# FFN and experts in one program, with two expert slots computed before the routing table is known

**Profile.** One profiled execution on the slowest core, in us unless ns is written; L12 is line 12 of the kernel. 1 busy time (PEld: TensorE's weight loads), 2 busy tenths in 40 slices (PEclk: granted clock), 3 DMA queues, 4 the chain that ended last, 5 costly groups with the idle time before them and its releaser, 6 DMA issues. The chain is left out here.

```text
span 817.2 us, 15691 instructions
## 1 busy us (share of the span) xinstructions
PE 734.1 (90%) x4201; PEld 606.5 (74%) x4202; DVE 463.8 (57%) x1137; ACT 382.5 (47%) x822; POOL 241.1 (30%) x241
## 2 busy tenths in 40 slices
PE   3899999999987999999999986299999989999982
PEld 2787787778775788888888874278888878887871
DVE  3878788787854676757575762634431156253313
ACT  3778777888860232322323421244532265444335
POOL 0756666575734222222222251000100001011002
PEclk9999999999998999999999997599999999999996
DMA  6554636454300030000000030756261158171600
GB/s 157 119 144 105 154 89 155 105 141 119 95 9 16 1 116 27 21 17 26 13 26 13 27 116 27 232 187 242 89 209 40 39 184 298 32 252 52 227 34 9
DMA packets 33955, 80.97 MB, mean 99 GB/s; under 512 B 4784, under 2 KB 8880, under 8 KB 33904
## 3 DMA queue, kind: packets, MB, share of 16 engines
q1 hardware_dynamic: 29808, 69.58, 29.0%
q0 software_dynamic: 3520, 9.74, 3.1%
q10 hardware_dynamic: 576, 1.06, 0.4%
HBM read 68.51 MB, written 13.69 MB: 101 GB/s over the span
## 5 line engine op out<-in xcount | busy, mean ns | idle before, releaser
L1318 POOL DMA_INDIRECT out<-moe_y,moe_token x25 | 29.2, 1167 | 274.0 <-ACT moe_y L1347 273.5
L374 DVE TENSOR_REDUCE att_neg_max<-att_s_ps 128x1 f32<-128x512 f32 (+3 forms) x112 | 58.0, 542 | 42.2 <-PE att_s_ps L479 21.5
L1404 DVE TENSOR_TENSOR moe_ht_lo<-moe_ht_ps,moe_ht_hi 128x1024 fp32r<-128x1024 f32 x25 | 30.6, 1223 | 87.8 <-ACT moe_ht_hi L1341 87.8
L293 ACT CAST att_pt_hi<-att_t_ps 128x512 fp32r<-128x512 f32 (+2 forms) x128 | 58.0, 479 | 47.9 <-PE att_t_ps L503 42.3
L1485 PE MATMUL moe_h_ps<-w_hi,moe_x_hi 128*128 x168 | 69.0, 411 | 4.8 <-DVE moe_x_lo L1400 2.2
L1517 PE MATMUL moe_y_ps<-w_hi,moe_ht_hi 128*128 x168 | 68.2, 406 | 2.2 <-DVE moe_ht_lo L1404 2.2
L381 DVE TENSOR_TENSOR att_pt_lo<-att_t_ps,att_pt_hi 128x512 fp32r<-128x512 f32 (+2 forms) x128 | 66.7, 541 | 1.8 <-ACT att_pt_hi L293 1.4
L1485 PE MATMUL moe_h_ps<-w_lo,moe_x_hi 128*128 x168 | 67.1, 399 | 0.0
L1485 PE MATMUL moe_h_ps<-w_hi,moe_x_lo 128*128 x168 | 67.0, 399 | 0.0
L1517 PE MATMUL moe_y_ps<-w_hi,moe_ht_lo 128*128 x168 | 66.3, 395 | 0.0
L1517 PE MATMUL moe_y_ps<-w_lo,moe_ht_hi 128*128 x168 | 66.3, 395 | 0.0
(11 more groups left out here) (235 smaller groups left out, 1937.8 us busy)
## 6 DMA issues: line engine op xcount, KB each, us to landing
w_raw<-in_w SPq DMA_DIRECT2D x64, 512.0 KB, 5.6
att_k_raw<-in_kT SPq DMA_DIRECT2D x32, 288.0 KB, 4.5
att_q_raw<-in_qT SPq DMA_DIRECT2D x32, 288.0 KB, 4.3
moe_x_row<-routed SPq DMA_DIRECT2D x25, 258.0 KB, 3.2
att_v_raw<-in_v SPq DMA_DIRECT2D x32, 160.0 KB, 2.8
att_w_raw<-in_w_in SPq DMA_DIRECT2D x8, 256.0 KB, 4.1
att_w_raw<-in_w_out SPq DMA_DIRECT2D x8, 256.0 KB, 3.7
routed<-ffn_padding SPq DMA_DIRECT2D x4, 258.0 KB, 4.1
```

The lines of the kernel that those rows point to most:

```text
L293: done = nc.scalar.copy(dst(pt_hi), src)
L374: done = v.tensor_reduce(neg_max[:, b, c:c + 1], score[u][:, c0:c0 + min(P * (i + 1), SEQ)], AX_X, ALU.max, negate=True)
L1318: g.indirect_dma_start(out, bass.IndirectOffsetOnAxis(ap=token[:, k:k + 1], axis=0), y[:, k % 2], None, bounds_check=TOKENS - 1, oob_is_er ...
L1404: v.tensor_tensor(ht_lo[:, :], ht_ps[:, :], ht_hi[:, :].bitcast(F32), ALU.subtract).then_inc(ht_lo_ready, 1)
```

**Starting point.**

| | before |
|---|---|
| time, median of 3 | 819.12 us |
| profiled execution, time / span | 819.02 us / 817.2 us |
| TensorE busy | 734.1 us (90%) |
| VectorE busy | 463.8 us (57%) |
| ScalarE busy | 382.5 us (47%) |
| GpSimd busy | 241.1 us (30%) |
| TensorE busy, tenths in 40 slices of the span | `3899999999987999999999986299999989999982` |
| granted TensorE clock, tenths in the same slices | `9999999999998999999999997599999999999996` |

**Task.**

```python
def _moe_ref(x, w_in, w_out, g_ln):               # x: 2304 x 512
    h = x @ w_in                                   # 512 x 1024
    ...
    solu = h * sm                                  # sm: softmax of h
    ln = (solu - mu) / np.sqrt(var + 1e-06) * g_ln
    return (ln @ w_out).astype(np.float32)         # 1024 x 512

def _moe2_ref(x, w_gate, w_output_gate, w1, w2):   # 8 experts
    logits = x @ w_gate
    e_idx = np.argmax(logits, axis=1)
    ...
    for e in range(E):
        mask = e_idx == e
        if not mask.any():
            continue
        h = np.maximum(x[mask] @ w1[e], 0.0)
        ye = h @ w2[e]
        out[mask] = gate_w[mask, None] * eom[mask, e, None] * ye
    return out.astype(np.float32)
```

**Patch.** FFN, routing and experts become one block. Token 0's expert (the first of the order) gets two early slots, which hold the first 256 rows of its region. These are complete once tiles 0 to 15 are scattered: where the region has fewer than 256 rows by then, the later rows go behind row 256, and the early padding, written ahead of the scatters (the first two tiles of every region), fills the hole. TensorE computes both early slots around the last gate, while VectorE makes the table. The split of w1 moves from the last FFN tiles to tiles 4 to 7, that of w2 from the experts' block to the last tile, and VectorE's second expert is known ahead of the table. The number of slots grows from 25 to 27, since `SPARE` goes from E - 1 to E + 1.

```diff
-SPARE = E - 1
+SPARE = E + 1
+UNROLL = 4
+EARLY = 2
...
         def _(sp):
             sp.dma_start(wg[:, :, :], w_gate).then_inc(loads, 16)
+            sp.wait_ge(consts, CONSTS)
+            for e in range(E):
+                for s in range(EARLY):
+                    sp.dma_start(routed[e * REGION + s * P:e * REGION + s * P + P, :], padding[:, :]).then_inc(ready, 16)
...
-            for c in W2_CHUNKS:
-                sp.wait_ge(raw_in[c], 16)
+
+            sp.wait_ge(x_lo_ready, TILES)
+            for half in (0, 1):
+                sp.wait_ge(scattered[half], 16 * FROZEN)
+            region = routed[0:E * REGION, :].rearrange("(e r) n -> e r n", r=REGION)
+            for s in range(EARLY):
+                sp.dma_start(x_row[:, s], region[bass.ds(e, 1), s * P:s * P + P, :].rearrange("e r n -> (e r) n")).then_inc(rows_in[s], 16)
             pad(sp, 0)
...
+            sp.wait_ge(tabled, SECOND_KNOWN)
+            nxt = sp.value_load(table[0:1, 5, 1:2], min_val=0, max_val=E - 1)
+            load_weights(0, nxt, (0, 1))
+            load_weights(0, nxt, W2_CHUNKS)
+            sp.wait_ge(tabled, TABLED)
+            load_weights(0, nxt, (2, 3))
...
-            with pool.Fori(1, TILES // 2 - 1) as t:
+            two_tiles(1)
+            two_tiles(2)
+            low_w1((0, 1))
+            two_tiles(3)
+            low_w1((2, 3))
+            with pool.Fori(4, TILES // 2 - 1) as t:
                 two_tiles(t)
-            low_w1((0, 1))
             scatter(TILES - 4, 0)
             invert_std(TILES - 1, 1)
-            low_w1((2, 3))
...
+                if last:
+                    act.wait_ge(h_ready, TILES)
+                    for c in W2_CHUNKS:
+                        act.wait_ge(raw_in[c], 16)
+                        nc.scalar.copy(w2_hi[:, 0, c % FIRST_W1, :], w_raw[:, c, :]).then_inc(high, 1)
...
+            x_high(0, 0)
             finish_row(TILES - 1, 1)
             gate_copy(TILES - 1, 1)
             gate_exp_steps(TILES - 1, 1)
+            relu(0)
+            x_high(1, 1)
+            h_high(0)
             pad(act, 1)
-            act.wait_ge(pads_stored[1], 16 * E // 2)
+            relu(1)
+            slot_scale(0, 0, first=True)
+            h_high(1)
+            act.wait_ge(tabled, ROWS_KNOWN)
+            act.wait_ge(padded, 16)
+            for half in (0, 1):
+                act.wait_ge(scattered[half], 16 * TILES // 2)
+                act.wait_ge(pads_stored[half], 16 * E // 2)
+            for s in range(EARLY, UNROLL):
+                r = act.value_load(table[0:1, 2, s:s + 1], min_val=0, max_val=DUMP)
+                act.dma_start(x_row[:, s], routed[bass.ds(r, P), :]).then_inc(rows_in[s], 16)
+            act.wait_ge(tabled, TABLED)
+            x_high(2, 0)
+            slot_scale(1, 1, first=True)
+            weight_highs(1, W1_CHUNKS)
+            relu(2)
+            x_high(3, 1)
+            weight_highs(1, W2_CHUNKS)
+            weight_highs(2, W1_CHUNKS)
...
+            for c in W2_CHUNKS:
+                dve.wait_ge(high, c + 1)
+                v.tensor_tensor(w2_lo[:, 0, c % FIRST_W1, :], w_raw[:, c, :], w2_hi[:, 0, c % FIRST_W1, :].bitcast(F32),
+                                ALU.subtract).then_inc(low, 1)
             gate_choice(TILES - 2, 0)
             gate_place(TILES - 2, 0)
+            x_low(0, 0)
             gate_choice(TILES - 1, 1)
             gate_place(TILES - 1, 1)
+            x_low(1, 1)
...
+            h_low(0)
...
+            assert steps == ROWS_KNOWN, steps
+            h_low(1)
...
+            def rank_and_rows():
+                rank(TILES - 2, 0)
+                turn_x(0, 0)
+
+            gate_turn(TILES - 2, 0)
+            gate_logits(TILES - 2, 0)
+            down(TILES - 1, 1, middle=rank_and_rows)
+            pe.wait_ge(low, CHUNKS // 2)
+            first_up(0, range(0, 2))
+            gate_turn(TILES - 1, 1)
+            first_up(0, range(2, 4))
+            gate_logits(TILES - 1, 1)
+            first_up(0, range(4, 8))
             turn_x(1, 1)
-            for s in range(UNROLL):
+            rank(TILES - 1, 1)
+            turn_h(0)
+            pe.wait_ge(gate, GATE * TILES)
+            t.matmul(g_ps[:, 0:E], ones_b[:, :], seen_b[:, :], start=True, stop=True).then_inc(counted, 1)
+            first_up(1, range(0, 8))
+            first_down(0, range(0, FC))
+            turn_h(1)
+            first_down(1, range(0, 4))
+            pe.wait_ge(tabled, TABLED)
+            turn_x(2, 2)
+            first_down(1, range(4, FC))
+            slot_up(2, 0)
+            turn_x(3, 3)
+            for s in range(EARLY, UNROLL):
                 slot(s, s)
```

More of the change, by code:

```diff
@@ L716, in pad, with hi_of, lo_of, read @@
                 eng.dma_start(routed[bass.ds(r, P), :], padding[:, :]).then_inc(pads_stored[half], 16)
+        def hi_of(c):
+            return exp_w["w1_hi" if c < FIRST_W1 else "w2_hi"], c % FIRST_W1
+        def lo_of(c):
+            return exp_w["w1_lo" if c < FIRST_W1 else "w2_lo"], c % FIRST_W1
+        x_row, sx_hi, sx_lo, hid, ht_hi, ht_lo, y, token, factor = (
+            slot_sb[n] for n in ("x_row", "x_hi", "x_lo", "hid", "ht_hi", "ht_lo", "y", "token", "factor"))
+        sh_ps, ht_ps = h_ps[:, 0], ct_ps
+        sx_ps, sy_ps = h_ps[:, 1, 0:D], h_ps[:, 1, D:2 * D]
+        rows_in = [sem(f"rows_in_{k}") for k in range(UNROLL)]
+        x_turned, sx_hi_ready, sx_lo_ready = sem("x_turned"), sem("sx_hi_ready"), sem("sx_lo_ready")
+        sh_ready, relu_ready = sem("sh_ready"), sem("relu_ready")
+        h_turned, ht_hi_ready, ht_lo_ready = sem("h_turned"), sem("ht_hi_ready"), sem("ht_lo_ready")
+        sy_ready, y_scaled = sem("sy_ready"), sem("y_scaled")
+        stored = [sem("stored_even"), sem("stored_odd")]
+        s_walked_v, s_walked_p, s_walked_s = sem("s_walked_v"), sem("s_walked_p"), sem("s_walked_s")
+        loaded = {}
+        def read(eng, what, slot, most, keep=True):
+            at = (id(eng), what, slot)
+            if type(slot) is not int:
+                return eng.value_load(table[0:1, what, bass.ds(slot, 1)], min_val=0, max_val=most)
+            if slot < UNROLL * whole or not keep:
+                return eng.value_load(table[0:1, what, slot:slot + 1], min_val=0, max_val=most)
+            if at not in loaded:
+                loaded[at] = eng.value_load(table[0:1, what, slot:slot + 1], min_val=0, max_val=most)
+            return loaded[at]
+        whole = (TILES - 1) // UNROLL
         block = ctx.enter_context(nc.Block())
@@ new lines, in _, with load_rows, load_weights @@
+            pad(sp, 0)
+            def load_rows(s, k, first=False):
+                if not first:
+                    sp.wait_ge(sx_lo_ready, s - UNROLL + 1)
+                r = read(sp, 2, s, DUMP)
+                sp.dma_start(x_row[:, k], routed[bass.ds(r, P), :]).then_inc(rows_in[k], 16)
+            def load_weights(e, nxt, chunks):
+                for c in chunks:
+                    sp.wait_ge(low, CHUNKS * e + c + 1)
+                    load_chunk(sp, w1, w2, w_raw, nxt, c, raw_in[c])
@@ new lines, in load_if_split, with slot @@
+            def load_if_split(s, chunks):
+                split = read(sp, 3, s, 1)
+                e = read(sp, 0, s, E - 1)
+                nxt = read(sp, 4, s, E - 1)
+                with sp.If(split == 1):
+                    load_weights(e + 1, nxt, chunks)
+            def slot(s, k, left=SLOTS):
+                if left > UNROLL:
+                    load_rows(s + UNROLL, k)
+                load_if_split(s, W2_CHUNKS)
+                if left > 1:
+                    load_if_split(s + 1, W1_CHUNKS)
@@ new lines, in _ @@
+            sp.wait_ge(tabled, SECOND_KNOWN)
[4 more added lines that the diff above has]
+            load_weights(0, nxt, (2, 3))
+            sp.wait_ge(padded, 16)
+            for half in (0, 1):
+                sp.wait_ge(scattered[half], 16 * TILES // 2)
+                sp.wait_ge(pads_stored[half], 16 * E // 2)
+            with sp.Fori(0, whole) as t:
+                for k in range(UNROLL):
+                    slot(UNROLL * t + k, k)
@@ L736, in _ @@
+            for s in range(UNROLL * whole, SLOTS):
+                slot(s, s % UNROLL, left=SLOTS - s)
+            used = sp.value_load(table[0:1, 5, 0:1], min_val=1, max_val=E)
+            for c in range(CHUNKS):
+                wait_alone(sp, raw_in[c], 16 * used + 16, s_walked_s)
         @block.gpsimd
@@ L820, in _, with slot @@
             scatter(TILES - 1, 1)
-            pool.wait_ge(padded, 16)
-            for b in (0, 1):
-                pool.wait_ge(scattered[b], 16 * TILES // 2)
+            def slot(s, k):
+                wait_alone(pool, y_scaled, s + 1, s_walked_p)
+                g.indirect_dma_start(out, bass.IndirectOffsetOnAxis(ap=token[:, k:k + 1], axis=0), y[:, k % 2], None,
+                                     bounds_check=TOKENS - 1, oob_is_err=False).then_inc(stored[k % 2], 16)
+            with pool.Fori(0, whole) as t:
```

(151 more changed lines are left out.)

301 lines of the change are left out of this document (70 added, 231 removed).

**Effect.** The kernel now needs 0.81% less time.

The changed kernel took 813.06 us, the median of 4 runs (809.57 to 814.96), against 819.11 us before: a ratio of 0.9919, 95% interval 0.9893 to 0.9945. So it is faster, by some 6 us and not by 13.5. A second set of six runs gave 812.02 us (810.63 to 813.02), ratio 0.9922 (0.9895 to 0.9949), beside eleven runs of the kernel before of 814.65 to 820.85 us, median 818.79. Both kernels differ from execution to execution by up to 6 us.

The account below looks back on a forecast made before the run. FFN and experts were taken as bound by TensorE, with little for it to do between them. From 819 us, 21 saved in that hole and 7 added for two unused slots gave 805 us; predicted 805.5, range 800 to 812.

Parts of the forecast that it names:

- Both halves of the mechanism: Two early slots fill TensorE's hole around the table, removing about 21 us; two added unused slots cost about 7 us.
- the first term: From the last FFN row through the early slots: filling TensorE's hole removes about 21 us.
- a single wait: Around the early slots: about 2 us of extra wait for VectorE's low half of the hidden rows.
- The hole: Around the last gate and table: third slot's products end near 553 instead of 574, about 21 us less.
- the table stay behind the matmuls: During the early slots: the table, about 2 us longer, stays behind matmuls.
- three slots beyond 543.35: Kernel before, from the first down-product's start: three slots at 12.5 us each ended near 574.
- Two more unused slots: At the end: unused slots pass one by one behind the last real one; two more cost about 7 us.
- The rival: Gaps around the gate: TensorE at 1.2 GHz, five products some 4 us longer each, table last, about 825 us; slower 0.04.

**Why the prediction had the direction right and the size wrong.**

**Main cause.** The changed kernel took 813.06 us against 819.11, some 6 us less, where 13.5 were forecast. Before, TensorE did next to nothing for some 18 us (0.5 us of work between 506 and 524 us) while VectorE made the routing table and the first rows were stored and loaded by it; computing two slots of the first expert there shortened the stretch from the last FFN row to slot 2's output from 71.3 to 54.1 us. Some 1.8 us of this are the clock: before, the first expert product behind the idle time took 7.63 us and the next 5.86, and in the filled hole none takes more than 5.9. The two unused slots that the change adds at the end gave back about 8: with 25 slots instead of 27 the changed kernel takes 804.45 us instead of 812.02. Both halves of the mechanism were foreseen. The forecast sum was -21 + 7 = -14 us. The ordinary execution of the changed kernel that was traced gives a span 7.1 us shorter than before, 810.1 against 817.2. The step that failed is the first term, the walk through the hole with a single wait in it; three terms that the sum put at nothing, and the spread between executions, took the rest.

1. **The hole, forecast -21 us, measured -17.4.** The prediction let the second early slot end 30 us and the third slot 50 us behind the last FFN row, and counted one wait of about 2 us, for the low half of the hidden rows. They ended 32.3 and 54 us behind it. TensorE waits 7.3 us there: 2.4 for that low half, 1.7 for slot 2's rows, 1.5 for two ReLUs, and 1.7 for low halves of rows, of which 1.4 because the weight splits of the second expert stand ahead in ScalarE's and VectorE's order (four casts, 3.90 us from 533.71, ahead of slot 2's ReLU). The prediction also had the table stay behind the matmuls. Its chain did, but the rows that are loaded by it came 1.7 us late; with the second expert's weights held back the loads took 3.3 us instead of 6.0 and this wait was gone. (Its words "three slots beyond 543.35" at 12.5 us would give 581; the 574 it used is right, two slots of 12.5 us and a product of 5.6: that product ended at 573.97.) Not in the forecast was the FFN's end: without w1's split beside the last tiles, rows 15 to 17 take 20.8 us instead of 22.7, which gives 1.9 us back. With that move alone in the kernel before they take 20.4 us, and the whole kernel takes 818.19 against 818.92 us, which is no measurable gain: in its trace 2.6 us were lost to the lower clock behind it.
2. **Two more unused slots, forecast +7, measured +6.9 in the last stretch.** Their output scalings stand 3.4 and 3.5 us apart. The term is right, but not complete: TensorE also reads two more row starts ahead of slot 16, and its idle time there is 1.75 us instead of 0.44; with 25 slots it is 0.44 again.
3. **The rest of the end, forecast 0, measured +1.6.** Behind the last store's issue the span runs 6.3 us instead of 4.6. Why is open; it is 6.2 with 25 slots.
4. **The clock, taken as unchanged, measured +1.5 at the last product.** Ahead of it TensorE waits 2.2 to 2.3 us in both kernels. In the trace of before the 24 matmuls behind this wait took 5.87 us, in five traces of the changed kernel and its variants 7.4. With matmuls that nobody reads in this wait they took 5.85 us. The median of the kernel did not follow (809.94 us against 810.12 without them). In the traced execution the clock fell 50 us earlier, at another wait, for the same 1.5 us; a trace without these fillers shows that fall too, so it is not shown that they caused it. Why the clock falls at the last product in the changed kernel and not before, with the same wait, is open. Elsewhere its fall differs between executions of one kernel: behind a wait of 3.35 us ahead of the first FFN product, the first 24 matmuls took 7.34 us in one trace of the changed kernel and 8.33 in the other. The Trainium skill (TensorE: Matmul & The Clock Gate, Part 1) says of a kernel's start that the number of matmuls at the lower clock varies from run to run; here the same shows in the middle of a kernel.
5. **The start.** In the ordinary execution FFN row 0 comes 1.3 us later than in the trace of before, in the fastest one 1.1 us earlier. It is taken for the spread between executions: the traces of the changed kernel and its variants have row 0 from 278.3 to 280.9 us, and the two of the kernel before and its variant, at 279.6 and 278.8, lie within.

These sum to the difference: +1.3 (start) - 1.9 (FFN's end) - 17.4 (hole) + 2.3 (slots 3 to 20: 1.3 for the reads and 1.5 for the clock, the others together 0.5 shorter) + 8.6 (end) = -7.1 us.

**The rival.** The strongest way to end slower was that the gaps around the gate hold TensorE at 1.2 GHz through five products. It did not come about: the products around the table took 5.6 to 5.8 us, with a granted clock of 1.0 from 500 to 770 us in both traces of the changed kernel. Its price was too high as well: the prediction gave each such product 4 us more, and where one ran into the lower clock it took 7.4 us instead of 5.85; the longest in any trace was 8.58 us, for the first product behind the whole hole in the kernel before with w1's split moved. Its weak form can't be excluded. With fillers in these gaps the medians were 810.12 and 809.94 us against 812.02, and when the row loads were put ahead of the weight loads, one product behind the gaps took 7.39 us instead of 5.84. None of the changed kernel's longer executions was traced, so it stays open whether those of 813 to 815 us lose their time there.

**What it would have taken.** A walk through the new order with measured durations, wait by wait, and not a sum of TensorE's work plus one wait; the later end of the kernel for every added slot, loop exit included; and a median that allows for an ordinary execution.

**What to carry to other kernels.**

When work is moved into a hole, the hole does not vanish but breaks into short waits, here of up to 2.4 us, one for each hand-over that no independent product covers: list them in the new order of each engine, with the engine's other work ahead of them. Count what a change adds for the worst case (here two spare slots that this input never uses) at its price in time: 7.6 us of a gain of 14.3. And where waits of 2 us stand ahead of long products, treat a fall of the clock, 1.5 us each here, as a part of the range that moves about between executions: closing one such wait left the median where it was, and the one traced execution had lost the same time at another.

**What the runs showed of the hardware that was not expected.**

- Two row loads of 258 KB took 6.0 us to land while weights were loading, and 3.3 us when the weights were held back. In the changed kernel the DMA engines moved 388 to 399 GB/s from 520 to 528 us. The Trainium skill (DMA: Bandwidth & Descriptors, Specifications) gives 435 GB/s as the fabric's ceiling; by this figure the mean of 393 here is 90% of the ceiling, an estimate. The profile shows the DMA engines as busy all the time in these 8 us (a share of 1.04), so the rows shared full engines with weights that were not yet needed.
- An unused slot, without any product of TensorE, costs 3.4 to 3.5 us in the middle of a row of such slots, by casts, reads of the table and turns that pass one engine after the other; with two more such slots TensorE's idle time at the loop's exit, where it reads their row starts, is 1.3 us longer.
- The kernel with 25 slots repeated within 0.3 us (804.42 to 804.68, n = 4), while its neighbours on the same chip spread by 2.4 to 4 us.
